# A wait at the end of GpSimd's program for the landing of all output scatters

### Which function is being tuned?

```python
def reference(**kwargs):
    ...
    attn_out = _attn_ref(**attn_kwargs)
    B, H, S, D = attn_out.shape
    x = np.ascontiguousarray(attn_out.transpose(0, 2, 1, 3)).reshape(B * S, H * D)
    x = _moe_ref(x=x, **moe_kwargs)
    return _moe2_ref(x=x, **moe2_kwargs)

def _moe2_ref(x, w_in, w_out, a, b) -> np.ndarray:
    h = x @ w_in
    h2 = h * h
    h3 = h2 * h
    P = a[0] + a[1] * h + a[2] * h2 + a[3] * h3
    Q = 1.0 + np.abs(b[0]) * np.abs(h) + np.abs(b[1]) * h2
    g = P / (Q + 1e-06)
    return (g @ w_out).astype(np.float32)
```

### What was edited?

GpSimd's program gets one more instruction after the loop of scatters: a wait until `o_out` has reached 16 * NT, that is until all 24 scatters have landed. SyncE's wait for the same value stays as it is.

```diff
@@ -635,6 +635,8 @@
                     pool.indirect_dma_start(out=out[:, :], out_offset=bass.IndirectOffsetOnAxis(ap=ids[:, 0, j:j + 1], axis=0),
                                             in_=obuf[:, j // 2, (j % 2) * DM:(j % 2 + 1) * DM], in_offset=None)\
                         .then_inc(o_out, 16)
+
+            pool.wait_ge(o_out, 16 * NT)
```

### Where does the old version spend its time?

How to read it: one execution, slowest core, us unless ns; L and a number is a source line. 1 busy time by engine, 2 the same in 40 slices (tenths; PEclk the granted TensorE clock), 3 DMA queues, 4 the chain that set the end, 5 groups by cost and what they waited for, 6 DMA issues and landing times.

```text
span 1116.4 us, 19594 instructions
## 1 busy us (share of the span) xinstructions
PE 1088.4 (97%) x5911; PEld 878.1 (79%) x5912; DVE 921.7 (83%) x1844; ACT 593.2 (53%) x1060; POOL 259.6 (23%) x191
## 2 busy tenths in 40 slices
PE   6999999899999999999999999999999999999997
PEld 4777777678888888888787888888888888888885
DVE  5788888759898989898859979977986986987975
ACT  6878888322323232323257556556655665655663
POOL 1022111255756666564300002002001002000101
PEclk9999999999999999999999999999999999999999
DMA  8999771288877978796531010010001002000000
GB/s 200 251 288 262 175 204 50 72 249 298 273 237 262 313 224 282 252 294 219 179 98 38 1 39 38 1 39 38 0 31 45 0 0 72 5 0 10 29 1 38
DMA packets 155754, 142.52 MB, mean 128 GB/s; under 512 B 106160, under 2 KB 122032, under 8 KB 154672
## 3 DMA queue, kind: packets, MB, share of 16 engines
q0 software_dynamic: 27584, 92.48, 24.2%
q1 hardware_dynamic: 127824, 49.19, 17.6%
q10 hardware_dynamic: 288, 0.13, 0.0%
HBM read 118.70 MB, written 23.32 MB: 127 GB/s over the span
## 4 chain that ended last, share of the span: by engine, by line
PE 70%; DVE 8%; DMA 1%; ACT 1%; issue 1%; POOL 0%; POOLq 0%; ACTq 0%; DVEq 0%
PE bank L1177 23%; PE bank L1178 23%; PE bank L1179 23%; DVE bank L1704 1%; DVE poly L1800 1%; DVE poly L1798 1%; PE bank L1249 1%; DVE poly L1813 1%; DVE gl L1822 1%; DMA routed_x<-xt,slot_now 0%; DVE quot_a L1792 0%; DVE quot_a L1816 0%; DVE quot_a L1807 0%; DVE w_lo L1768 0%; DVE quot_b L1816 0%
## 5 line engine op out<-in xcount | busy, mean ns | idle before, releaser
L1704 DVE STREAM_TRANSPOSE bank<-hbuf 32x256 f32<-32x256 f32 x464 | 211.5, 456 | 28.7 <-ACT hbuf L781 22.2
L499 POOL TENSOR_TENSOR w_lo<-stage,w_hi 128x2048 fp32r<-128x2048 f32 x32 | 147.6, 4614 | 66.4 <-DMA w_hi<-in_moe_w_dram 32.6
L1177 PE MATMUL bank<-w_hi,gh 128*128 128x512 f32 x384 | 150.5, 392 | 0.3 <-DVE gl L1822 0.3
L1177 PE MATMUL bank<-x2Th,w_hi 128*128 128x512 f32 x384 | 149.5, 389 | 0.5 <-DVE poly L1800 0.5
L1179 PE MATMUL bank<-w_hi,gl 128*128 128x512 f32 x384 | 149.5, 389 | 0.0
L1178 PE MATMUL bank<-w_lo,gh 128*128 128x512 f32 x384 | 149.4, 389 | 0.0
L1179 PE MATMUL bank<-x2Th,w_lo 128*128 128x512 f32 x384 | 149.4, 389 | 0.0
L1178 PE MATMUL bank<-x2Tl,w_hi 128*128 128x512 f32 x384 | 149.4, 389 | 0.0
L635 POOL DMA_INDIRECT out_dram<-stage,ids x24 | 29.6, 1235 | 510.1 <-ACT stage L895 494.4
L1177 PE MATMUL bank<-w_hi,xTh 128*128 (+1 forms) x240 | 97.1, 405 | 0.8 <-DVE xTl L1610 0.8
L1178 PE MATMUL bank<-w_lo,xTh 128*128 (+1 forms) x240 | 94.2, 392 | 0.0
(11 more groups left out here) (228 smaller groups left out, 2225.8 us busy)
## 6 DMA issues: line engine op xcount, KB each, us to landing
w_hi<-in_moe_w_dram POOLq DMA_DIRECT2D x32, 1024.0 KB, 7.8
stage<-in_moe_w_dram POOLq DMA_DIRECT2D x32, 1024.0 KB, 8.2
routed_y<-ybuf SPq DMA_DIRECT2D x31, 256.0 KB, 3.4
xg<-routed_x SPq DMA_DIRECT2D x122, 64.0 KB, 5.1
x<-routed_y SPq DMA_DIRECT2D x6, 1056.0 KB, 5.1
kraw<-in_k_dram SPq DMA_DIRECT2D x24, 256.0 KB, 4.8
qraw<-in_q_dram SPq DMA_DIRECT2D x24, 256.0 KB, 4.5
vraw<-in_v_dram SPq DMA_DIRECT2D x24, 256.0 KB, 3.9
```

What stands on the lines that cost most here:

```text
L499: pool.tensor_tensor(w_lo[:, at:at + CH], stage[:, c % 2, :], w_hi[:, at:at + CH].bitcast(F32), ALU.subtract).then_inc(chunk_ready, 1)
L1177: pe.matmul(dst, lhs_hi, rhs_hi, start=first, stop=False)
L1704: ins = dve.transpose(HB_ps[k][r * QD:(r + 1) * QD, :, q % 2 * QD:(q % 2 + 1) * QD], rows)
```

### What were the times without the change?

| what | kernel before |
|---|---|
| median of 3 executions | 1112.43 us |
| lowest and highest | 1112.42 and 1115.11 us |
| span of the profiled execution | 1116.4 us |
| TensorE busy, share of the span | 97% |
| VectorE busy, share of the span | 83% |
| ScalarE busy, share of the span | 53% |
| GpSimd busy, share of the span | 23% |
| mean granted TensorE clock | 0.996 |

### What did the forecast say?

The prediction took GpSimd, last at the final meeting of engines, to set the end, the question being how much drain remains after the landing. It summed 1112.4 + 0 = 1112.4 us, range 1109.6 to 1115.3 us.

### What happened to the run time?

The kernel needs nearly the same time, 0.17% more.

The changed kernel takes 1114.86 us as the median of 12 executions (1114.25 to 1116.4), where the kernel before took 1112.70 us in 12 executions measured with it. The ratio is 1.0017 with a 95% interval of 1.0009 to 1.0024: slower by 1.0 to 2.7 us; the two medians differ by 2.2 us. That is a small loss, clear of the noise.

What follows compares the result with a forecast made beforehand.

Steps and rivals of the forecast that it cites:

- likeliest case: End of program: GpSimd's pending work runs on regardless; drain begins at 1113.2, still ends at 1116.2 us; change 0, 1112.4 us.
- a drain lasts as long as what is pending: Drains at program end and start: length follows pending work; GpSimd's goes on 3.0 us past the landing.
- The slower way: GpSimd's end drain: its 5.8 us of closing work starts only when reached, ending near 1119.0 us, 2.8 us later: 1115.2 us.
- no case passes 0.3%: Whole kernel: none of three cases alone exceeds 3.3 us; chances faster 0.05, within 0.88, slower 0.07.
- The quick way out: GpSimd's end drain: only slow to notice the landing; begun after it, costs some 0.2 us, saving about 2.6 us: 1109.8 us.

### Why was the prediction wrong?

**The main cause.** GpSimd's drain at the end of the program does 4.7 us of closing work for DMAs that the engine issued earlier; with another drain put ahead of the 24 output scatters it was 2.0 us. Behind the last scatter this work begins only when the drain is reached and the engine's own instructions are done. Before the change it started right behind the last scatter (1111.48 us) and hid the 1.7 us that this scatter needs to land. The wait makes the two follow each other. The tail from the last scatter's start to the span's end went from 5.9 to 7.8 us, and the time rose by the same 1.9 us (ratio 1.0017). With a wait for the first 20 scatters only, long landed, the kernel took the time of before (ratio 0.9999); with the full wait kept and GpSimd's drain left out it was faster than before (ratio 0.9975).

**The step that failed.** The likeliest case of the prediction was that GpSimd's work behind the landing runs "whatever the engine waits for", so that the drain, begun later, ends at the same time and the sum is 0. That was an assumption about when the work starts, and no row bore it out. With 5.7 us of fills in place of the wait, the drain was reached 4.1 us after the landing and still took 4727 ns. With one drain put ahead of the scatter loop, GpSimd sat idle for 69 us with 20 of the 24 scatters issued, and the last drain still took 2020 ns, 82 ns for each of the 24. The work does not go on in the background, neither under other instructions nor in idle time.

**The premise behind it.** I read the drains of ScalarE (627 ns), VectorE (730 ns) and SyncE (7 ns), and the 184 ns of GpSimd's at the program's start, as "a drain lasts as long as what is pending". For GpSimd that is false: 4727 ns with every scatter landed and nothing executing. Its length follows what the engine has issued since its last drain: with all scatters landed it took 46 ns after none, 379 ns after four scatters, 2020 ns after 24 and 4727 ns after 124 DMAs. GpSimd had issued no DMA ahead of the drain at the program's start, which is not the same as none being under way.

**The slower way.** The mechanism that the prediction named for the slower side, closing work that starts only when the drain is reached, is the one that acts. Its size was too large, 2.8 us for 1.9 us, and it was not the forecast: that the measured time lies between 1109.6 and 1115.3 us is owed to this way, up to which the range was drawn. I took all 5786 ns of the drain as closing work, but its first 1.05 us (from 1110.43 to 1111.48 us) was GpSimd still executing the last scatter; in the trace after it is 4727 ns. Subtracting the overlap that could be read from the same rows would have given the landing as SyncE sees it, the step to the drain, the closing work and the meeting, 1113.2 + 0.2 + 4.7 + 0.2 = 1118.3 us, for the end of a span of 1116.4, the 1.9 us that were measured.

**What held.** That nothing ahead of the last scatter changes, that SyncE's branch marks the landing, that GpSimd comes last at the meeting, and that no case passes 0.3%. The quick way out, a drain that notices an earlier landing at once, did not happen: with all scatters landed the drain was shorter by 1.06 us (5786 to 4727 ns), the time in which it had waited for the engine.

### What carries over to other kernels?

When an engine already waits for the landing of the last transfers, a second wait on an engine with a long drain behind it is no safety for free: it takes away the overlap between that drain and the landing. Look at the DRAIN rows at the end of the block, subtract what the engine was still executing, and ask whether the rest starts by itself or only when it is reached. GpSimd's drain can be paid ahead of time: one drain in an idle stretch before the scatter loop cut the last one from 4727 to 2020 ns and the kernel, wait and all, to 0.9989 of before (0.9979 to 0.9998). Such a drain needs a long idle stretch: this one, behind a fetch of weights under way, took 9.5 us itself. More was gained with GpSimd's drain left out and the waits for the landing kept, 0.9975 of before; whether another kernel may leave it out is not shown here.

### What did the runs show of the hardware?

GpSimd's drain with no transfer under way was not short. It took 46 ns with no DMA issued since the drain before it, 379 ns with four scatters, 2020 ns with 24, and 4724 and 4727 ns with 92 and 124 DMAs: about 82 ns for each scatter, and no more for 124 DMAs than for 92. With scatters under way it ended after their landing (about 2.0 us behind the last of four, where the landing took 1.7 us), and behind the last fetch of weights it took 9.6 us. The Trainium skill, page "VectorE: DVE Perf Modes", section "The DRAIN you can't avoid", tells of boilerplate drains in the preamble and postamble of about 12 ns, constant, on all five engines. The drains at the end of this kernel's block are put there by the kernel itself, and the figure is not to be carried over to them: SyncE's took 7 ns, but GpSimd's in the same place up to 4727 ns.

Why landed DMAs cost GpSimd anything is not shown by these runs. The Trainium skill, page "DMA: Bandwidth & Descriptors", section "SWDGE vs HWDGE vs iDMA", says that DMAs issued from GpSimd have their descriptors computed by software on that engine and appended to rings. That the drain goes through such rings would fit a price for each scatter and a ceiling, but it is argued, not measured.
